# Second group's convolution sums: six plain additions on VectorE in place of six reductions

### What is the reference?

```python
# x [4, 4096, 192], weight_gen [4, 4096, 8, 7], w_in [192, 2048], w_out [2048, 192], all float32
w = exp(weight_gen - max(weight_gen, -1)); w = w / (sum(w, -1) + 1e-9)     # 7 taps for each of 8 heads
conv[b, s, h*24:(h+1)*24] = sum over k in 0..6 of w[b, s, h, k] * x_pad[b, s + k, h*24:(h+1)*24]   # causal
h = conv @ w_in                                                            # [16384, 2048]
g = where(h >= 1, h, where(h <= -1, 0, (h + 1)**2 / 4))
out = g @ w_out                                                            # [16384, 192]
```

### What does the change do?

Three pairs of additions on VectorE take the place of the six reductions: behind the gates of tiles 4, 7 and 10 it adds two taps each to conv[1]. The taps' own buffer goes; GpSimd writes them into conv[1] and the three tap buffers, four ahead of the first pair, the fifth after it, and the last two after the second pair. VectorE waits, ahead of a pair, until GpSimd has reached a certain low part, and GpSimd goes on once the pair is done. The third low part of w_out moves ahead of the second pair, and its high part from ScalarE's tile 7 to tile 5. The main part is turned behind tile 11 and the rest behind tile 12 (12 and 11 before); the copy of the turned rest is made by ScalarE and not by a DMA; the softmax steps for the third group come one or two tiles later. ScalarE issues the loads of the second group's weight_gen ahead of those of w_in's second rest chunk.

```diff
-HIGHS_AFTER = {1: ("out", 1), 2: ("in", 4), 3: ("in", 5), 5: ("in", 6), 6: ("in", 7), 7: ("out", 2),
+HIGHS_AFTER = {1: ("out", 1), 2: ("in", 4), 3: ("in", 5), 5: ("out", 2), 6: ("in", 6), 7: ("in", 7),
                9: ("out", 3)}
-EARLY_TAPS = 4
-SECOND_SUMS_AFTER = {5: (0, 0), 6: (0, 1), 7: (0, 2), 9: (1, 0), 10: (1, 1), 11: (1, 2)}
+SECOND_SUMS_AFTER = {4: (1, 2), 7: (3, 4), 10: (5, 6)}
-FIRST_MAIN_AFTER, FIRST_REST_AFTER = (12, 9), (11, 12)
-SECOND_REST_HIGH_AFTER = 10
+FIRST_MAIN_AFTER, FIRST_REST_AFTER = (11, 9), (12, 12)
-FIRST_SOFTMAX_AFTER = ({8: ("max",), 13: ("sum", "inverse")}, {2: ("max",), 10: ("sum", "inverse")})
-EXP_AFTER, FIRST_EXP_AFTER = 7, (12, 10)
+FIRST_SOFTMAX_AFTER = ({8: ("max",), 15: ("sum", "inverse")}, {2: ("max",), 10: ("sum", "inverse")})
+EXP_AFTER, FIRST_EXP_AFTER = 7, (14, 10)
...
+        def second_place(k):
+            return conv[1] if k == 0 else tap[(k - 1) % 3]
+
         def convolve_second(pool):
+
             def taps(first, last):
                 for k in range(first, last):
-                    tap_product(nc.gpsimd, 1, k, second_taps[:, k]).then_inc(second_tap_made, 1)
+                    tap_product(nc.gpsimd, 1, k, second_place(k)).then_inc(second_tap_made, 1)
 
             pool.wait_ge(x_loaded[1], 16 * QUADS)
             pool.wait_ge(taps_ready, 2)
-            taps(0, EARLY_TAPS)
+            pool.wait_ge(first_conv_done, 1)
+            taps(0, 4)
             out_low(pool, nc.gpsimd, 1).then_inc(out_low_done, 1)
             in_low(pool, nc.gpsimd, 4).then_inc(in_low_done, 1)
             in_low(pool, nc.gpsimd, 5).then_inc(in_low_done, 1)
-            pool.wait_ge(first_conv_done, 1)
+
+            pool.wait_ge(second_tap_added, 2)
+            taps(4, 5)
+            out_low(pool, nc.gpsimd, 2).then_inc(out_low_done, 1)
+
+            pool.wait_ge(second_tap_added, 4)
             nc.gpsimd.memset(x_in[0][:, 0:PAD, :], 0.0).then_inc(x_padded, 1)
-            taps(EARLY_TAPS, K)
             in_low(pool, nc.gpsimd, 6).then_inc(in_low_done, 1)
             in_low(pool, nc.gpsimd, 7).then_inc(in_low_done, 1)
+            taps(5, K)
...
                 if is_second(pair, b):
-                    out_low(pool, nc.gpsimd, 2).then_inc(out_low_done, 1)
                     shift(pool, nc.gpsimd, *after(pair, b))
-                    out_low(pool, nc.gpsimd, 3).then_inc(out_low_done, 1)
+                    out_low(pool, nc.gpsimd, W_CHUNKS - 1).then_inc(out_low_done, 1)
...
             for q in range(QUADS):
+                load_gen(act, 0, 1, q)
+            for q in range(QUADS):
                 load_rest(act, 1, q)
-            for q in range(QUADS):
-                load_gen(act, 0, 1, q)
...
+                        if b == 0 and is_first(pair) and n == rest_after(pair, b) + 1:
+                            act.wait_ge(rest_turned, 2)
+                            nc.scalar.activation(xt_rest[1][:], rest_turn[:], ACT.Copy).then_inc(xt_rest_copied, 16)
...
-            def second_sum(late, piece):
...
-                nc.vector.tensor_reduce(to[:, steps, chans],
-                                        second_taps[:, taps, steps, chans].rearrange("p k t c -> p t c k"),
-                                        AX.X, ALU.add).then_inc(done, 1)
+            def second_sum(k):
+
+                if k in (1, 2):
+                    dve.wait_ge(in_low_done, 6)
+                elif k in (3, 4):
+                    dve.wait_ge(out_low_done, 3)
+                dve.wait_ge(second_tap_made, K if k > 4 else k + 1)
+                if k > 1:
+                    dve.wait_ge(second_tap_added, k - 1)
+                nc.vector.tensor_tensor(conv[1][:], conv[1][:], second_place(k)[:], ALU.add
+                                        ).then_inc(conv_done if k == K - 1 else second_tap_added, 1)
...
                         if b == 0 and is_first(pair) and n in SECOND_SUMS_AFTER:
-                            second_sum(*SECOND_SUMS_AFTER[n])
+                            for k in SECOND_SUMS_AFTER[n]:
+                                second_sum(k)
```

More of the change, by code:

```diff
@@ L102, in build @@
         tap = [sb(f"tap{b}", [P, STEP, CH]) for b in range(3)]
-        second_taps = sb("second_taps", [P, K + 1, STEP, CH])
         rest_parts = sb("rest_parts", [P, STEP, 2 * REST], F32R)
@@ L162, in build @@
         second_tap_made = sem("second_tap_made")
-        second_early_summed = sem("second_early_summed")
-        second_rest_summed = sem("second_rest_summed")
-        second_main_summed = sem("second_main_summed")
+        second_tap_added = sem("second_tap_added")
         first_tap_summed = sem("first_tap_summed")
@@ L217, in rest_after @@
             return FIRST_REST_AFTER[b] if is_first(pair) else REST_AFTER
-        def rest_high_after(pair, b):
-            return SECOND_REST_HIGH_AFTER if b == 0 and is_first(pair) else main_after(pair, b)
         def has_next(pair, b):
@@ L373, in body @@
                         reload(pair + 1, b)
-                    if has_next(pair, b):
+                    if has_next(pair, b) and not (b == 0 and is_first(pair)):
                         copy_rest(*after(pair, b))
@@ L603, in rest_high @@
             def rest_high(pair, b):
[L605 to L608, removed]
+                wait_conv(act, pair, b)
                 wait(act, rest_turned, pair, 2, b)
@@ L680, in body @@
                             exponent(pair + 1, b)
-                        if n == rest_high_after(pair, b) and has_next(pair, b):
+                        if n == main_after(pair, b) and has_next(pair, b):
                             rest_high(*after(pair, b))
```

### What does the profiler show before the change?

One profiled execution on the slowest core, in us unless ns is written; L12 is line 12 of the kernel. 1 busy time (PEld: TensorE's weight loads), 2 busy tenths in 40 slices (PEclk: granted clock), 3 DMA queues, 4 the chain that ended last, 5 costly groups with the idle time before them and its releaser, 6 DMA issues.

```text
span 1205.3 us, 21360 instructions
## 1 busy us (share of the span) xinstructions
PE 1191.7 (99%) x6720; PEld 1073.1 (89%) x6720; DVE 807.8 (67%) x1337; ACT 898.9 (75%) x1775; POOL 774.9 (64%) x546
## 2 busy tenths in 40 slices
PE   8899999999999999999999999999999999999998
PEld 7799999999998999999998899999999999999888
DVE  6966666666666666666666666666666666666665
ACT  5677777777777777777777777777777777777775
POOL 7578677655776556776556775567765567766500
PEclk9899999999999999999999999999999999999999
DMA  8202222201222202222012222012221022220000
GB/s 170 49 1 45 44 44 44 44 23 20 44 44 44 43 0 44 44 44 44 25 19 44 44 44 44 8 35 44 44 44 28 15 44 44 44 44 19 3 36 14
DMA packets 172391, 45.59 MB, mean 38 GB/s; under 512 B 161236, under 2 KB 163668, under 8 KB 172372
## 3 DMA queue, kind: packets, MB, share of 16 engines
q1 hardware_dynamic: 167428, 44.55, 17.5%
q10 hardware_dynamic: 4944, 0.80, 0.4%
HBM read 24.62 MB, written 12.58 MB: 31 GB/s over the span
## 4 chain that ended last, share of the span: by engine, by line
PE 96%; POOL 2%; issue 1%; DMA 1%; DVE 0%; ACTq 0%; ACT 0%; DVEq 0%; POOLq 0%
PE slot L879 49%; PE acc L905 47%; POOL second_taps L394 1%; DMA gen_in<-in_weight_gen 1%; POOL out_parts L516 0%; POOL in_main_low L510 0%; POOL in_rest_low L510 0%; ACTq L297 0%; ACTq L270 0%; DVE out_sb L774 0%; DVE gen_shift L475 0%; POOL rest_parts L495 0%; DVE xt_low L820 0%; DVE gen_sum L703 0%; DVE tap_w L484 0%
## 5 line engine op out<-in xcount | busy, mean ns | idle before, releaser
L905 PE MATMUL acc<-out_parts,gate_high 128*128 128x384 f32 x2048 | 613.6, 356 | 3.9 <-POOL out_parts L516 3.9
L719 DVE TENSOR_TENSOR gate_low<-slot,gate_high 128x512 fp32r<-128x512 f32 x512 | 353.6, 691 | 384.8 <-ACT gate_high L600 384.8
L905 PE MATMUL acc<-out_parts,gate_low 128*128 128x192 f32 x2048 | 513.5, 251 | 0.0
L589 ACT ACTIVATE half_relu<-slot 128x512 f32<-128x512 f32 x512 | 307.9, 601 | 261.9 <-PE slot L879 254.6
L905 PEld LDWEIGHTS acc<-out_parts,gate_high 128*128 128x128 f32 x2048 | 385.1, 188 | 34.1 <-DVE out_sb L774 8.4
L905 PEld LDWEIGHTS acc<-out_parts,gate_low 128*128 128x128 f32 x2048 | 390.4, 191 | 18.4
L713 DVE SCALAR_TENSOR_TENSOR slot<-slot,square 128x512 f32<-128x512 f32 x512 | 353.0, 689 | 0.8 <-ACT square L595 0.8
L595 ACT ACTIVATE square<-half_relu 128x512 f32<-128x512 f32 x512 | 325.2, 635 | 0.0
L600 ACT ACTIVATE gate_high<-slot 128x512 fp32r<-128x512 f32 x512 | 304.1, 594 | 27.5 <-DVE slot L713 25.0
L394 POOL TENSOR_TENSOR tap<-x_in,tap_w 128x768 f32<-128x768 f32 x180 | 277.5, 1549 | 0.0
L422 POOL TENSOR_TENSOR conv<-conv,tap 128x768 f32<-128x768 f32 x120 | 222.3, 1853 | 0.0
(11 more groups left out here) (70 smaller groups left out, 545.5 us busy)
## 6 DMA issues: line engine op xcount, KB each, us to landing
x_in<-in_x SPq DMA_DIRECT2D x122, 132.0 KB, 3.0
out<-out_sb SPq DMA_DIRECT2D x31, 384.0 KB, 2.9
xt_rest<-rest_turn SPq DMA_DIRECT2D x31, 256.0 KB, 2.3
gen_in<-in_weight_gen SPq DMA_DIRECT2D x122, 28.0 KB, 2.2
out_raw<-in_moe_w_out SPq DMA_DIRECT2D x4, 384.0 KB, 5.6
in_main<-in_moe_w_in SPq DMA_DIRECT2D x8, 64.0 KB, 3.8
in_main<-in_moe_w_in SPq DMA_DIRECT2D x4, 128.0 KB, 4.4
in_rest<-in_moe_w_in SPq DMA_DIRECT2D x4, 128.0 KB, 4.6
```

What stands on the lines that cost most here:

```text
L589: nc.scalar.activation(half_relu[n % 2][:], tile_slot(n)[:], ACT.Relu, scale=0.5, bias=0.5).then_inc(relu_done, 1)
L719: nc.vector.tensor_tensor(gate_low[GATE_AT[n]][:], tile_slot(n)[:], gate_high[GATE_AT[n]][:].bitcast(F32), ALU.subtract).then_inc(gate_low ...
L905: ins = nc.tensor.matmul(dst, stationary, moving, start=(n == 0 and j == 0), stop=(n == NT - 1 and j == 1))
```

### How long did it take before?

| | |
|---|---|
| median of three runs | 1206.09 us |
| the profiled execution's own time | 1207.13 us |
| its span, first to last instruction | 1205.3 us |
| TensorE busy | 1191.7 us (99%) |
| VectorE / ScalarE / GpSimd busy | 807.8 / 898.9 / 774.9 us |
| TensorE busy in 35-40, 40-45, 45-50, 50-55, 55-60 us | 3.90, 3.71, 2.34, 5.00, 5.00 us |
| its granted clock there | 1.00, 1.00, 0.59, 0.73, 1.00 |

### Did it help?

The edit hardly moved the run time (-0.32%).

| | before | after |
|---|---|---|
| median | 1206.26 us (8 executions, 1205.5 to 1206.95) | 1202.37 us (8, 1202.09 to 1202.69) |
| ratio | | 0.9968, 95% interval 0.9957 to 0.9979 |
| span of the profiled execution | 1205.3 us | 1200.3 us |

The account below looks back on a forecast made before the run. TensorE was taken as the bound: 8.1 us lost in its first 58 us, less 2.3 that stay, gives 5.8, cut to 5.4 for w_in's loads; from 1206.09 that forecast 1200.7 us, range 1198.7 to 1204.7.

Parts of the forecast that it names:

- The bound, and what is lost: TensorE bounds the kernel from its first tile; only its losses in the first 58 us count, 8.1 us in all.
- The long wait goes: GpSimd makes w_out's third low part near 35.5, ten microseconds early; TensorE's 3.88 us wait and the slow clock go.
- The pairs of additions: VectorE, second group's sums: 12.4 becomes 5.5 us; first pair loses about 1 us at tile 8, third about 0.8, turning 0.5.
- the sum ended at 58 us: TensorE up to the second group's tile 0 at 58.08: 8.1 - 2.3 = 5.8 us gained there, taken as the kernel's gain.
- The loads of weight_gen: w_in's loads, now issued behind the second gen: a little taken off the gain, 5.8 to 5.4 us.
- The other side: w_in's second rest chunk 3 us late, each pair 2 us more behind GpSimd: about 1207.5 us; slower by over 0.2%: 0.06.

### Why the direction was right and the size was too large

The main cause of the measured 3.9 us: TensorE, which bounds the kernel, no longer waits 3.88 us for the third low part of w_out, and no longer runs on at half clock behind that wait, and VectorE's cheaper sums (6.1 us of additions for 12.1 us of reductions) let it use the time. Both are needed for the whole gain. With the low part moved alone the kernel took 1204.5 us (before 1206.1 to 1206.3); with all of the change but that move, the low part left behind the second group's rest part, it took 1208.9, since TensorE then waited 6.82 us; with both, 1202.4. Where the time went, by starts of tiles (us; a tile is 128 hidden units, 16 to a group, counted from the start; without a wait it takes 2.29):

| stretch | before, the trace read | before, another execution | after |
|---|---|---|---|
| start of tile 4 | 22.39 | 21.57 | 21.33 |
| tile 4 to 8 | 9.23 | 9.24 | 10.68 |
| tile 8 to 12 | 10.82 | 10.82 | 9.51 |
| tile 12 to 16 | 15.64 | 14.84 | 10.26 |
| tile 16 to 21 | 11.64 | 11.65 | 12.94 |
| start of tile 21 | 69.72 | 68.12 | 64.72 |

From tile 21 on all three are the same: 1135.6 us to the end of the span. Against the trace read, the two stretches from tile 8 to 16 give 6.7 us (1.31 and 5.38), the start 1.06, and the first pair of additions and the eviction (the copy and sum of the first group's finished outputs out of the accumulators) take 2.75 back (1.45 and 1.30): 5.0 between the traces. Of these, 1.1 isn't in the medians: the execution read before was 0.87 us above its median, the one after 0.28 below.

- **The bound, and what is lost.** The forecast said that only TensorE's waits in the first 58 us count, 8.1 us of them. That TensorE bounds the kernel was right. The 8.1 was true of the trace that was read, but that was one of the longer executions: about half of the kernel's executions have a mean clock of 0.998 or 0.999 (median 1205.6 us), the others 0.996 or 0.997 (1206.8 us), and the stretch with the long wait and the slow clock took 0.80 us more in the trace read than in the other (15.64 - 14.84). The forecast took a loss read from an execution of 1207.13 us off a median of 1206.09; the difference of 1.0 us was there to be seen.
- **The long wait goes.** Right: the low part ends at 34.79, as forecast near 35.5, and the clock stays at 1.00.
- **The pairs of additions.** Forecast: 1 us lost at tile 8 through the first pair, 0.8 through the third, 0.5 for turning the second group, 2.3 in all. Measured against 9.15 us for four tiles: 1.53 from tile 4 to 8, 0.36 from 8 to 12 (the second pair, which the forecast gave nothing), 1.11 from 12 to 16 (the third pair and the turning; 1.3 forecast), 3.0 in all. An addition took 1.02 us and not 0.9, VectorE waited 1.16 us for the sixth low part (0.7 forecast) and 0.55 for the taps. The turning itself shows no wait of TensorE. VectorE's written wait ahead of the first pair is not the loss: without it that pair ran beside GpSimd and took 3.13 us instead of 2.05, and the kernel 1202.1 us.
- **The step that was wrong: the sum ended at 58 us.** The forecast took TensorE's gain at the second group's first tile (tile 16) as the gain of the kernel, and gave nothing for what follows. The traces have 6.3 us there (58.08 - 51.78) and 5.0 us five tiles later. ScalarE in the two timelines, before and then after, at the copy of the first group's outputs, which TensorE's first output products of the second group wait for (start us, us; in brackets the idle time and what ended it):

```profile
66.31 0.60 ACT L589 ACTIVATE half_relu<-slot 128x512 f32<-128x512 f32 x1 [0.68 <-PE slot L879]
66.80 0.59 ACT L600 ACTIVATE gate_high<-slot 128x512 fp32r<-128x512 f32 x1
67.28 1.01 ACT L628 ACTIVATE out_cross<-acc 128x192 f32<-128x192 f32 x4
```
```profile
60.85 0.59 ACT L589 ACTIVATE half_relu<-slot 128x512 f32<-128x512 f32 x1
61.79 0.60 ACT L600 ACTIVATE gate_high<-slot 128x512 fp32r<-128x512 f32 x1 [0.36 <-DVE slot L713]
62.29 0.99 ACT L625 ACTIVATE out_cross<-acc 128x192 f32<-128x192 f32 x4
```

  Before, from the end of TensorE's long wait on, ScalarE waits for TensorE at each tile: the wait had let ScalarE and VectorE catch up. After, ScalarE never waits for TensorE between 20 us and there, only for VectorE; the two are behind, work off a tile in 1.96 us against TensorE's 2.29, and reach the first group's outputs 1.3 us after TensorE has begun tile 20 (62.29 against 60.98; before 67.28 against 67.27). TensorE pays with a wait of 1.23 us. The chain of work that ended last says the same: before it runs on TensorE from 47.66 on, after it runs from 28 to 63.53 on GpSimd, VectorE and ScalarE alone. Three of its lines after (start us, us, engine, tile, line):

```profile
50.91 0.64 ACT xt_rest L684
...
62.42 0.25 DVE gate_low L719
...
63.53 0.50 PE acc L901 x2
```

  Two runs show that this is the backlog of VectorE and ScalarE. With additions of a sixteenth of the size that wait is gone too, and the kernel takes 1198.2 us. With the outputs taken sooner in the second group alone the wait falls to 0.18 us, but the third group has one of 0.27 and only 0.4 of the 1.0 us gained by tile 21 is left in the median. And in the kernel before with the low part moved alone, a wait of 0.48 us stood at the same place. Not told apart by a run: the copy of the turned rest, which the change gives to ScalarE, lies on that chain (0.64 us, first line), and so can be a part of the 1.23.
- **The loads of weight_gen.** The forecast took 0.4 us off for them. With the old order of loads the kernel takes 1202.2 us: they are worth nothing either way. The 1.06 us by which the trace after starts tile 4 sooner was in no term, and no run explains it; without it the traces would lie 3.9 us apart, so that their 5.0 comes near the forecast 5.4 by luck.
- **The other side.** Loads 3 us late and pairs waiting 2 us more did not happen; the second rest chunk of w_in held nothing up (first tile at 15.66, and 15.67 in the old order). The 1207.5 us named for this case doesn't follow from its terms: 3 us and three times 2 us on top of 1200.7, paid in full by TensorE, would be 1209.7.

A better version than both: first pair behind tile 5's gate, GpSimd's low parts in an order that leaves no wait at the second pair, and in every group the copy and sum of the last group's outputs ahead of tile 2's gate_high and gate_low. It takes 1196.7 us, 0.9922 (0.9908 to 0.9935) of before. Most of its gain over the change as made is none of the change's business: 0.11 us a group around the eviction (36.73 us a group after, and in the kernel before as well, against 36.62), some 3.3 us over 30 groups; what makes that time is not shown.

### What carries over to other kernels?

When a wait of the engine that bounds a kernel is taken away, the engines that feed it lose the time in which they caught up; so follow the sum past the point where the wait was, to the next place where their work meets the bounding engine, and ask whether they wait for it there or it for them. Before a profile is read for sizes, compare the profiled execution's own time with the median. And compare the period of a loop with the number of its steady steps: a tenth of a microsecond a group was in no list of waits here and was worth nearly as much as the whole change (3.3 us against 3.9).

### What did the runs show of the hardware?

- One wait of 3.8 us on TensorE is followed by a stretch at half clock (products 0.43 us apart at 48.85 and 49.28, 0.23 apart at 52.38 and 52.61 in the second trace of the kernel before). Its start and cost differ between the two traces of one and the same kernel: the granted clock of 45-50 and 50-55 us is 0.59 and 0.73 in one, 0.76 and 0.90 in the other, and the first product behind the wait takes 0.66 us in one, 0.41 in the other. The kernel's times go with the mean clock in two heaps, medians 1205.6 and 1206.8 us, where the kernel after, without the wait, spreads over 0.6 us in eight executions. After a wait of 6.82 us the first product took 0.66 us in the one trace of it. The Trainium skill ("TensorE: Matmul & The Clock Gate", section "Part 1: The HAM clock gate (the "warmup" mystery)") says that the number of slow matmuls at a kernel's start differs from run to run, and names the two levels, 1.2 and 2.4 GHz. It says this of a start; behind a wait, these two traces show the like, at half and at full clock.
- An addition of two SBUF tensors on VectorE that starts 0.04 us behind a GpSimd subtraction is put off by most of what is left of it: two additions took 3.13 us, against 2.05 with GpSimd idle, when 1.26 us of the subtraction were left, while GpSimd's 1.30 us did not change. A reduction beside GpSimd's multiplications took 2.06 us, and 1.97 with GpSimd idle.
